# Moving the attention matmuls of a fused attention and two-layer kernel into shared places between the big products

## The chip, the cores and the metric

The kernel runs on one core of a Trainium2 chip. The metric is the device time of one execution in microseconds (us). Three runs of the kernel before gave 1043.35, 1043.79 and 1044.78 us; their median is 1043.79 us.

## What is computed

The reference does three things in a row, all in float32:

```
for c in range(24):                                  # chunks of 32 queries, each head
    scores = q_c @ concat(mem_k, k[c*32-16 : c*32+40]).T / 8
    a = exp(scores - max) ; a = a / (sum(a) + 1e-9)
    attn[c] = a @ concat(mem_v, v[same window])
x = attn                                             # 3072 tokens x 512
h = x @ w_in ; y = (h * sigmoid(h)) @ w_out          # 512 -> 2048 -> 512
logits = y @ w_gate + modality_bias ; e = argmax(logits)
out = softmax(logits)[e] * (relu(y @ w1[e]) @ w2[e]) # one of 8 experts per token
```

## The kernel before

The tokens are cut into 8 blocks of 384. Attention of a block works on four head pairs (`p` = 0 to 3). The first dense layer pair (here "the big products") works on a block in 16 steps `f`, one for each 128 columns of the 2048 wide hidden layer. The program overlaps blocks: the function `step(it, ...)`, written once for each engine, holds the 16 steps of the big products for block `it` (1 to 8 in this text), attention for the block that is processed next, and routing (gate, rank, list of tokens) for the block that has just ended. `it` = 1, 2, 7, 8 and 9 are written out; 3 to 6 are a hardware loop that runs twice over a body of two. "Block 4" below is the stretch of `it` = 4. Attention takes place in `it` = 1 to 7, routing in 2 to 9. Before `it` = 1, `start()` does the attention of the first block alone. After them come the expert tiles, which the change does not touch.

What one step `f` does, with the lines of the profile:

- **TensorE (PE).** `first_product(f)`, L1246, 12 matmuls of 384 columns (three products of high and low parts for each of four slices of 128). Then `second_product(f-2)`, L1260, 9 matmuls of 512 columns. Around these two stand the small ones: `scores(it, p)`, L1207, and `values(it, p)`, L1231, each 12 matmuls in the program (24 in the trace) that use 64 of the array's 128 columns; `transpose_p` L1217, `transpose_y` L1274, `logits` L1291 and `rank`, which use all 128.
- **ScalarE (ACT)**, in step `f`: after `first_product(f)` the exponential L730 and the addition of one L733 for the sigmoid; then the attention work of that step: `softmax_exp` L640, `spread_q` L633 (the q of a pair is spread into `q_bd`, which the scores read), `move_pt` L649 (transposed probabilities into `prob_bd`, which the values read), `move_x` L658 and L660 (the values' result into `x_raw` and `x_hi`); in step 1 the three moves `move_y` L667 of the finished block's result out of PSUM; and last `g_hi` L769, the rounding of the gated hidden columns of step f-1.
- **VectorE (DVE).** `softmax_in` in steps 0, 3, 6, 9, `softmax_out` in steps 1, 4, 7, 10, and in every step the reciprocal L897 and the product L904 (`g_raw`).
- **GpSimdE (POOL).** `g_lo` L558, the low part of the hidden columns, on which `second_product(f)` waits (two steps later on PE); `rest_of_x` L482, the low part of x; in `it` = 1 also the low parts of the weights, L526.
- **SyncE.** The loads of q, k and v of a pair, each waiting for the buffer of the pair two before.

The order on every engine is the order of the program text. A wait stands in front of the instruction that needs it and holds back all that follows on its engine. The order of the small matmuls in a step of PE is this, cut to what matters:

```
for f in range(FC):
    p, third = divmod(f, 3)
    if attn and f == 0 and not first: scores(it, 0)
    if attn and p + 1 < PAIRS and third == 2: scores(it, p + 1)
    first_product(it, f, par)
    ...                                   # logits in f = 5, 8, 11; rank in f = 14
    if attn and p < PAIRS and third == 2: transpose_p(it, p)
    if attn and 1 <= p <= PAIRS and third == 0: values(it, p - 1)
    second_product(..., g = f - 2)
```

So before, `scores` stand alone in steps 0, 2, 5 and 8, between a second and a first product, and `values` alone in steps 3, 6, 9 and 12, between a first and a second product.

Of the kernel before, what the change touches and what calls it, by code (L numbers as in the profile page):

```python
# [35 lines left out]
PAIRS = HEADS // 2  # L36
QUADS = CHUNKS // 4
KC = D // P
FC = D_FF // P
# [42 lines left out]
def program(nc, q_t, k_ctx, v_ctx, ids, w_in, w_out, w_gate, bias, w1, w2, out):  # L82
# [4 lines left out]
    with ctx:  # L87
# [358 lines left out]
        def _(eng):  # L446
# [31 lines left out]
            def rest_of_x(it, p, par):  # L478

                need(eng, l1_done, (it - 1) * FC)  # L480
                alone(eng, x_hi_done, it * PAIRS + p + 1)
                eng.tensor_tensor(x_lo[:, par, p, :], x_raw[:, :], x_hi[:, par, p, :].bitcast(F32), ALU.subtract)\  # L482
                   .then_inc(x_split, 1)
# [52 lines left out]
            def step(it, par, attn, ffn, route, ahead):  # L536
                for f in range(FC):
                    i = (it - 1) * FC + f
                    if attn and f % 3 == 0 and f >= 3 and f < 3 + 3 * PAIRS:
                        rest_of_x(it, f // 3 - 1, par)  # L540
                    if isinstance(it, int) and it == 1:
                        rest_of_first(first_pieces(f))
                    if isinstance(it, int) and it == BLOCKS and f == 2:

                        known.append(load_early(eng))
                        with eng.If(known[0] > 0):
                            blocks_listed(SURE)
                            for j in range(EARLY):
                                first_ids(j)
                    if isinstance(it, int) and it == BLOCKS and f == 5:  # L550
                        with eng.If(known[0] > 0):
                            for j in range(EARLY):
                                gather(j, j, SURE * BLOCK)
                    if ffn:

                        need(eng, l2_done, i - 1)
                        eng.wait_ge(g_hi_done, i + 1)
                        eng.tensor_tensor(g_lo[:, f % 2, :], g_raw[:, f % 2, :], g_hi[:, f % 2, :].bitcast(F32),  # L558
                                          ALU.subtract).then_inc(g_split, 1)
                    if route and f == FC - 2:  # L560
                        list_tokens(it, 0)
                    if route and f == FC - 1:
                        list_tokens(it, 1)
                        list_tokens(it, 2)

            steps(eng, start, step)


# [49 lines left out]
        def _(eng):  # L618
# [98 lines left out]
            def step(it, par, attn, ffn, route, ahead):  # L717
                for f in range(FC):
                    i = (it - 1) * FC + f
                    p, third = divmod(f, 3)  # L720
                    if isinstance(it, int) and it == 1:
                        round_first(first_pieces(f))
                    if ffn:

                        eng.wait_ge(l1_done, i + 1)
                        need(eng, g_done, i - 1)
                        if isinstance(i, int) and i == 0:

                            eng.wait_ge(zero_stored, 16)
                        eng.activation(sig[:, f % 2, :], h_bank[f % 2][:, 0:BLOCK], ACT.Exp, scale=-1.0)\  # L730
                           .then_inc(e_done, 1)
                        eng.wait_ge(e_done, i + 1)
                        eng.activation(sig[:, f % 2, :], sig[:, f % 2, :], ACT.Copy, bias=1.0).then_inc(d_done, 1)  # L733
                    if attn and p < PAIRS and third == 0:
                        softmax_exp(it, p)
                    if attn and p + 1 < PAIRS and third == 0:
                        spread_q(it, p + 1)
                    if ahead and f == FC - 3:
                        spread_q(it + 1, 0)
                    if attn and p < PAIRS and third == 2:  # L740
                        move_pt(it * PAIRS + p)
                    if attn and 1 <= p <= PAIRS and third == 0:
                        move_x(it, p - 1, par)
                    if route and f == LAG - 1:
                        for t in range(TT):
                            move_y(it, t)
                    for t in tiles_at(it, f, 4) if route else ():
                        move_yt(it, t)
                    if route and f == 12:
                        gate_exp(it)  # L750
                    if route and f == 14:
                        store_rows(it)
                    if isinstance(it, int) and it == BLOCKS and f == 2:
                        known.append(load_early(eng))
                    if isinstance(it, int) and it == BLOCKS and f in START_SLOTS:
                        j = START_SLOTS.index(f)
                        with eng.If(known[0] > 0):
                            round_rows(j, j, soon=True)
                    if isinstance(it, int):

                        n = (it - BLOCKS) * FC + f - PRELOAD
                        if 0 <= n < PER_EXPERT:
                            eng.wait_ge(e_loaded[n // PER_CHUNK], 16)
                            round_piece(piece(0, n))
                    if (ffn and not (isinstance(i, int) and i == 0)) or (route and not ffn and f == 0):

                        eng.wait_ge(g_done, i)
                        need(eng, l2_done, i - 2)
                        eng.activation(g_hi[:, 1 - f % 2, :], g_raw[:, 1 - f % 2, :], ACT.Copy).then_inc(g_hi_done, 1)  # L769

            steps(eng, start, step)


# [421 lines left out]
        def _(eng):  # L1195
# [146 lines left out]
            def step(it, par, attn, ffn, route, ahead):  # L1342
                for f in range(FC):
                    p, third = divmod(f, 3)
                    if attn and f == 0 and not (isinstance(it, int) and it == 1):
                        scores(it, 0)
                    if attn and p + 1 < PAIRS and third == 2:
                        scores(it, p + 1)
                    if ffn:
                        if isinstance(it, int) and it == 1:  # L1350

# [20 lines left out]
                    if attn and p < PAIRS and third == 2:  # L1372
# [1 line left out]

                            need(eng, yt_moved, (it - 2) * TT + p)
                        transpose_p(it, p)
                    if attn and 1 <= p <= PAIRS and third == 0:
                        if route:

                            need(eng, route_step, (it - 2) * ROUTE + (p == PAIRS))  # L1380
                        values(it, p - 1)
                    if ffn and f >= LAG:
                        g = f - LAG
                        if isinstance(it, int) and it == 1:
                            eng.wait_ge(lo_split, (g // PER_CHUNK * 2 + 1) * PER_CHUNK + g % PER_CHUNK + 1)
                        second_product((it - 1) * FC + g, g, it - 1)
# [140 lines left out]
```

## Time and profile before

| | before |
|---|---|
| median of 3 runs | 1043.79 us |
| span of the profiled execution, first to last instruction | 1038.6 us |
| around the span (median less span) | 5.2 us |
| PE busy | 977.9 us, 94% of the span |
| DVE, ACT, POOL busy | 634.9, 421.7, 302.2 us |
| mean granted TensorE clock | 0.981 |

The profile records one execution. Its span lies 5.2 us under the median of the runs; that rest is the launch and the end, outside the first and last instruction. PE's busy time is a sum of overlapping, modelled matmul durations: a busy PE can still lose time where the next matmul begins later than it could. So the starts in the timeline are what is to be read, not the busy share. The steps of the big products fill the span from about 36 us to about 685 us, the expert tiles the rest.

### The profile page before, as it was taken

What the parts mean: (1) busy time and instruction counts of PE and PEld (TensorE: products, weight loads), DVE (VectorE), ACT (ScalarE), POOL (GpSimd) and SP (SyncE); (2) the same over time, 40 slices, a digit from 0 to 9 for tenths busy, and PEclk for the clock granted to TensorE, in tenths of its full rate; (3) what the DMA queues carried; (4) which work ended last, traced back from release to release, by engine and by line L of the source; (5) the groups of instructions that cost most, each with busy time, mean ns of one, the idle gap of its engine ahead of it and who ended that gap; (6) DMA issues with size and microseconds to landing.
All of it is one profiled execution on the core that took longest, in us unless ns stands there. A gap on an engine that the chain in (4) does not pass through costs nothing.

```text
span 1038.6 us, 18384 instructions
## 1 busy us (share of the span) xinstructions
PE 977.9 (94%) x6148; PEld 841.2 (81%) x6149; DVE 634.9 (61%) x877; ACT 421.7 (41%) x856; POOL 302.2 (29%) x318
## 2 busy tenths in 40 slices
PE   4799999999999999999999999985999999999993
PEld 3688889888888888888988889864888888888872
DVE  4587887877877778887887777962532422222221
ACT  5666454454454354454454434441322322222220
POOL 4577222322322232232332232231222222222211
PEclk9799999999999999999999999997999999999997
DMA  7821021121212322111220012220511111111111
GB/s 277 304 78 54 24 76 46 63 66 50 70 39 77 61 49 76 55 54 40 85 57 20 1 47 87 72 73 21 194 53 53 33 41 41 41 41 41 41 41 33
DMA packets 31258, 69.36 MB, mean 67 GB/s; under 512 B 5343, under 2 KB 9439, under 8 KB 31168
## 3 DMA queue, kind: packets, MB, share of 16 engines
q1 hardware_dynamic: 22064, 48.29, 14.7%
q0 software_dynamic: 5904, 13.57, 4.3%
q10 hardware_dynamic: 3200, 6.34, 1.6%
q8 instruction: 51, 0.84, 0.4%
q14 instruction: 39, 0.32, 0.1%
HBM read 55.43 MB, written 13.02 MB: 66 GB/s over the span
## 4 chain that ended last, share of the span: by engine, by line
PE 86%; DVE 5%; DMA 3%; ACT 2%; issue 2%; POOL 1%; POOLq 0%; ACTq 0%; DVEq 0%
PE bank L1260 24%; PE bank L1246 24%; PE bank L1457 13%; PE bank L1326 13%; PE bank L1231 2%; PE bank L1207 2%; DVE sig L897 2%; PE bank L1468 2%; PE bank L1291 2%; DMA token_lists<-token,slot 1%; PE bank L1217 1%; PE bank L1315 1%; PE bank L1274 1%; DMA q_in<-q_t 1%; ACT q_bd L633 1%
## 5 line engine op out<-in xcount | busy, mean ns | idle before, releaser
L897 DVE RECIPROCAL sig<-sig 128x384 f32<-128x384 f32 x128 | 326.5, 2551 | 107.6 <-ACT sig L733 106.4
L558 POOL TENSOR_TENSOR g_lo<-g_raw,g_hi 128x384 fp32r<-128x384 f32 x128 | 129.5, 1012 | 425.5 <-ACT g_hi L769 396.2
L730 ACT ACTIVATE sig<-bank 128x384 f32<-128x384 f32 x128 | 62.8, 491 | 298.3 <-PE bank L1246 298.1
L1246 PE MATMUL bank<-x_hi,w_hi 128*128 128x384 f32 x512 | 177.9, 347 | 1.5 <-DVE g_raw L904 1.5
L1246 PE MATMUL bank<-x_lo,w_hi 128*128 128x384 f32 x512 | 172.3, 337 | 1.4 <-issue 1.4
L1246 PE MATMUL bank<-x_hi,w_lo 128*128 128x384 f32 x512 | 173.3, 338 | 0.0
L1260 PE MATMUL bank<-w_hi,g_hi 128*128 128x512 f32 x384 | 157.6, 410 | 5.0 <-POOL g_lo L558 4.7
L1260 PE MATMUL bank<-w_hi,g_lo 128*128 128x512 f32 x384 | 151.1, 394 | 0.0
L1260 PE MATMUL bank<-w_lo,g_hi 128*128 128x512 f32 x384 | 150.8, 393 | 0.0
L1246 PEld LDWEIGHTS bank<-x_hi,w_hi 128*128 128x128 f32 x512 | 96.7, 189 | 7.8 <-issue 1.1
L1246 PEld LDWEIGHTS bank<-x_lo,w_hi 128*128 128x128 f32 x512 | 96.7, 189 | 3.1
L1246 PEld LDWEIGHTS bank<-x_hi,w_lo 128*128 128x128 f32 x512 | 96.5, 188 | 1.5 <-issue 1.5
L1260 PEld LDWEIGHTS bank<-w_hi,g_hi 128*128 128x128 f32 x384 | 72.1, 188 | 21.9 <-POOL g_lo L558 6.7
L1260 PEld LDWEIGHTS bank<-w_hi,g_lo 128*128 128x128 f32 x384 | 72.0, 188 | 16.1
L1326 PE MATMUL bank<-w_hi,xs_hi 128*128 128x512 f32 x200 | 82.0, 410 | 1.1 <-issue 1.1
L1457 PE MATMUL bank<-w_hi,hid_hi 128*128 128x512 f32 x200 | 81.2, 406 | 1.8 <-DVE hid_lo L1037 1.5
L1260 PEld LDWEIGHTS bank<-w_lo,g_hi 128*128 128x128 f32 x384 | 72.3, 188 | 11.3
L1326 PE MATMUL bank<-w_lo,xs_hi 128*128 128x512 f32 x200 | 79.7, 398 | 0.0
L1326 PE MATMUL bank<-w_hi,xs_lo 128*128 128x512 f32 x200 | 79.7, 398 | 0.0
L1046 DVE TENSOR_SCALAR y_out<-bank,gate 128x512 f32<-128x512 f32 x25 | 18.8, 750 | 99.6 <-PE bank L1457 99.4
L1457 PE MATMUL bank<-w_lo,hid_hi 128*128 128x512 f32 x200 | 79.3, 396 | 0.0
L1457 PE MATMUL bank<-w_hi,hid_lo 128*128 128x512 f32 x200 | 79.2, 396 | 0.0
(167 smaller groups left out, 1399.9 us busy)
## 6 DMA issues: line engine op xcount, KB each, us to landing
k_in<-k_ctx SPq DMA_DIRECT2D x32, 384.0 KB, 4.2
v_in<-v_ctx SPq DMA_DIRECT2D x32, 384.0 KB, 3.3
w_raw<-w SPq DMA_DIRECT2D x8, 1024.0 KB, 5.4
token_rows<-y_sb ACTq DMA_DIRECT2D x8, 774.0 KB, 3.6
q_in<-q_t SPq DMA_DIRECT2D x32, 192.0 KB, 3.5
w_raw<-w_in SPq DMA_DIRECT2D x4, 1024.0 KB, 6.6
w_raw<-w_out SPq DMA_DIRECT2D x4, 1024.0 KB, 8.2
list_id<-token_lists POOLq DMA_DIRECT2D x28, 0.5 KB, 2.2
```

The lines of the kernel that those rows point to most:

```text
L558: eng.tensor_tensor(g_lo[:, f % 2, :], g_raw[:, f % 2, :], g_hi[:, f % 2, :].bitcast(F32), ALU.subtract).then_inc(g_split, 1)
L730: eng.activation(sig[:, f % 2, :], h_bank[f % 2][:, 0:BLOCK], ACT.Exp, scale=-1.0)\
L897: eng.reciprocal(s, s).then_inc(r_done, 1)
L1046: eng.tensor_scalar(y_out[:, i % 2, :], y_bank[0][:, :], gate[:, i % QUAD:i % QUAD + 1], None, ALU.mult)\
L1207: mm = eng.matmul(scores_of(it, p)[lo:lo + KEYS, (c // 2) * KEYS:(c // 2 + 1) * KEYS], q_bd[:, c, :], k_in[:, p % 2, c * KEYS:(c + 1) * KE ...
L1231: mm = eng.matmul(dst, v_in[:, p % 2, g * HEAD_DIM:(g + 1) * HEAD_DIM], prob_bd[:, g, :, :].rearrange("p t s -> p (t s)"), start=True, sto ...
L1246: mm = eng.matmul(h_bank[f % 2][:, 0:BLOCK], a, b, start=(k == 0 and n == 0), stop=(k == KC - 1 and n == 2))
L1260: mm = eng.matmul(y_bank[t][:, :], a, b, start=(f == 0 and n == 0), stop=(f == FC - 1 and n == 2))
L1291: mm = eng.matmul(o_bank[:, at:at + EXPERTS], y_t[:, t, k, :], wg[:, k, :], start=(k == 0), stop=(k == KC - 1))
L1326: mm = eng.matmul(up_bank(j, n)[:, :], a, b, start=(k == 0 and m == 0), stop=(k == KC - 1 and m == 2))
L1457: mm = eng.matmul(y_bank[0][:, :], a, b, start=(f == 0 and m == 0), stop=(f == FE - 1 and m == 2))
L1468: tr = eng.transpose(b[:, f * P:(f + 1) * P], hid[:, n * 512 + f * P:n * 512 + (f + 1) * P], ident[:, :])
```

## The change

`scores(it, p+1)` moves from step 3p+2 (ahead of the first product) to step 3p+1 (behind the first product), right behind `values(it, p-1)`, which moves from step 3p to step 3p+1. `scores(it+1, 0)` of the next block moves from its own step 0 to step 10 of the block before, behind `values(it, 2)`. With this `move_x` on ACT and `rest_of_x` on POOL move one step later too, and `spread_q(it+1, 0)` on ACT moves from step 13 to step 9. DVE's and SyncE's orders stay as they are. No work is added or taken away.

```diff
@@ POOL, step
-                    if attn and f % 3 == 0 and f >= 3 and f < 3 + 3 * PAIRS:
+                    if attn and f % 3 == 1 and f >= 4 and f < 4 + 3 * PAIRS:
                         rest_of_x(it, f // 3 - 1, par)
@@ ACT, step
-                    if ahead and f == FC - 3:
+                    if ahead and f == 3 * (PAIRS - 1):
                         spread_q(it + 1, 0)
                     if attn and p < PAIRS and third == 2:
                         move_pt(it * PAIRS + p)
-                    if attn and 1 <= p <= PAIRS and third == 0:
+                    if attn and 1 <= p <= PAIRS and third == 1:
                         move_x(it, p - 1, par)
@@ PE, step
-                    if attn and f == 0 and not (isinstance(it, int) and it == 1):
-                        scores(it, 0)
-                    if attn and p + 1 < PAIRS and third == 2:
-                        scores(it, p + 1)
                     if ffn:
...
                         transpose_p(it, p)
-                    if attn and 1 <= p <= PAIRS and third == 0:
+                    if attn and 1 <= p <= PAIRS and third == 1:
                         if route:
 
                             need(eng, route_step, (it - 2) * ROUTE + (p == PAIRS))
                         values(it, p - 1)
+                    if attn and p + 1 < PAIRS and third == 1:
+                        scores(it, p + 1)
+                    if ahead and p == PAIRS - 1 and third == 1:
+                        scores(it + 1, 0)
```

What this does to PE's order in step 4 of `it` = 2. Of before, the values stand in step 3, between a first and a second product (the scores of that pair come only in step 5):

```order
L1246 MATMUL bank<-x_hi,w_lo 128x384
L1231 MATMUL bank<-prob_bd,v_in 64x2x32 [waits x_hi_done,v_loaded0,pt_ready]
L1231 MATMUL bank<-prob_bd,v_in 64x2x32 x11
L1260 MATMUL bank<-w_hi,g_hi 128x512 [waits g_split]
L1260 MATMUL bank<-w_lo,g_hi 128x512
```

Of the change, step 4:

```order
L1246 MATMUL bank<-x_hi,w_lo 128x384
L1231 MATMUL bank<-prob_bd,v_in 64x2x32 [waits x_hi_done,v_loaded0,pt_ready]
L1231 MATMUL bank<-prob_bd,v_in 64x2x32 x11
L1207 MATMUL bank<-k_in,q_bd 64x64 [waits soft_step,k_loaded0,q_ready]
L1207 MATMUL bank<-k_in,q_bd 64x64 x11
L1260 MATMUL bank<-w_hi,g_hi 128x512 [waits g_split]
```

The scores now follow the values with nothing between, and both stand ahead of the second product.

The other place is the beginning of `it` = 2 on PE, from the last matmuls of step 1 to the second product of step 2. `g_split` is what POOL's `g_lo` signals. Of before:

```order
L1260 MATMUL bank<-w_hi,g_lo 128x512
L1207 MATMUL bank<-k_in,q_bd 64x64 [waits soft_step,k_loaded1,q_ready]
L1207 MATMUL bank<-k_in,q_bd 64x64 x11
L1246 MATMUL bank<-x_hi,w_hi 128x384 [waits g_done]
...
L1246 MATMUL bank<-x_hi,w_lo 128x384
L1217 MATMUL bank<-ident,prob 128x128 [waits pt_ready,soft_step]
L1217 MATMUL bank<-ident,prob 128x128 x2
L1260 MATMUL bank<-w_hi,g_hi 128x512 [waits y_moved,g_split]
```

Of the change, the scores stand ahead of the last second product of the block before:

```order
L1246 MATMUL bank<-x_hi,w_lo 128x384
L1207 MATMUL bank<-k_in,q_bd 64x64 [waits soft_step,k_loaded1,q_ready]
L1207 MATMUL bank<-k_in,q_bd 64x64 x11
L1260 MATMUL bank<-w_hi,g_hi 128x512 [waits g_split]
...
L1260 MATMUL bank<-w_hi,g_lo 128x512
L1246 MATMUL bank<-x_hi,w_hi 128x384 [waits g_done]
...
L1217 MATMUL bank<-ident,prob 128x128 x2
L1260 MATMUL bank<-w_hi,g_hi 128x512 [waits y_moved,g_split]
```

Between that second product and the next one (`y_moved,g_split`) there were the scores, a first product and the transposes; now there are only the last two.

## Rows read from the trace of the kernel before

**Rows 1.** The page: the span, and PE's busy time, share and instructions.

```profile
span 1038.6 us, 18384 instructions
...
PE 977.9 (94%) x6148; PEld 841.2 (81%) x6149; DVE 634.9 (61%) x877; ACT 421.7 (41%) x856; POOL 302.2 (29%) x318
```

**Rows 2.** Waits of PE, whole span: us in total, times, longest us.

```profile
PE bank L1260 <- POOL g_lo L558: 4.7, 4, 1.6
```

**Rows 3.** Timeline of PE, block 4, around scores: start us, us, what.

```profile
301.28 0.40 PE L1260 MATMUL bank<-w_lo,g_hi 128*128 128x512 f32 x1
301.51 0.40 PE L1260 MATMUL bank<-w_hi,g_lo 128*128 128x512 f32 x1
301.84 0.92 PE L1207 MATMUL bank<-k_in,q_bd 128*64 128x64 f32 x24
...
302.97 0.33 PE L1246 MATMUL bank<-x_lo,w_hi 128*128 128x384 f32 x1
```

**Rows 4.** The same scores, asked for a window that leaves out four matmuls.

```profile
302.00 0.75 PE L1207 MATMUL bank<-k_in,q_bd 128*64 128x64 f32 x20
```

**Rows 5.** Timeline of PE, block 4, around values (starts 310.34 to 311.18).

```profile
309.89 0.33 PE L1246 MATMUL bank<-x_lo,w_hi 128*128 128x384 f32 x1
310.07 0.34 PE L1246 MATMUL bank<-x_hi,w_lo 128*128 128x384 f32 x1
...
311.52 0.40 PE L1260 MATMUL bank<-w_lo,g_hi 128*128 128x512 f32 x1
```

**Rows 6.** Timeline of PE, start of the program, scores followed by values.

```profile
33.65 1.55 PE L1207 MATMUL bank<-k_in,q_bd 128*64 128x64 f32 x24 [2.17 <-ACT q_bd L633]
34.98 1.49 PE L1231 MATMUL bank<-prob_bd,v_in 128*64 128x64 f32 x24
...
36.89 0.52 PE L1246 MATMUL bank<-x_lo,w_hi 128*128 128x384 f32 x1
37.21 0.52 PE L1246 MATMUL bank<-x_hi,w_lo 128*128 128x384 f32 x1
```

**Rows 7.** Timeline of PE, steps 1 and 2 of block 4.

```profile
283.66 0.34 PE L1246 MATMUL bank<-x_hi,w_lo 128*128 128x384 f32 x1
284.04 0.50 PE L1260 MATMUL bank<-w_hi,g_hi 128*128 128x512 f32 x1
284.38 0.40 PE L1260 MATMUL bank<-w_lo,g_hi 128*128 128x512 f32 x1
...
287.46 0.34 PE L1246 MATMUL bank<-x_lo,w_hi 128*128 128x384 f32 x1
...
289.73 0.49 PE L1260 MATMUL bank<-w_hi,g_hi 128*128 128x512 f32 x1
```

**Rows 8.** Timelines of ACT and of POOL in the same stretch.

```profile
286.53 1.58 ACT L667 ACTIVATE y_sb<-bank 128x512 f32<-128x512 f32 x3 [1.45 <-PE bank L1260]
287.98 0.54 ACT L769 ACTIVATE g_hi<-g_raw 128x384 fp32r<-128x384 f32 x1
...
288.60 1.00 POOL L558 TENSOR_TENSOR g_lo<-g_raw,g_hi 128x384 fp32r<-128x384 f32 x1 [2.19 <-ACT g_hi L769]
```

**Rows 9.** Timeline of PE, step 2 of block 8, without scores and transposes.

```profile
614.09 0.34 PE L1246 MATMUL bank<-x_hi,w_lo 128*128 128x384 f32 x1
615.53 0.50 PE L1260 MATMUL bank<-w_hi,g_hi 128*128 128x512 f32 x1 [1.10 <-POOL g_lo L558]
```

**Rows 10.** PE in block 1, step 4, and ACT in block 2, step 0.

```profile
58.21 0.47 PE L1260 MATMUL bank<-w_hi,g_hi 128*128 128x512 f32 x1 [0.88 <-POOL g_lo L558]
...
118.26 0.53 ACT L640 ACTIVATE prob<-prob 128x384 f32<-128x384 f32 x1 [0.99 <-DVE prob L876]
```

**Rows 11.** POOL and PE in block 4, g_lo of step 7 and its product.

```profile
324.11 1.01 POOL L558 TENSOR_TENSOR g_lo<-g_raw,g_hi 128x384 fp32r<-128x384 f32 x1 [4.97 <-ACT g_hi L769]
...
327.41 0.50 PE L1260 MATMUL bank<-w_hi,g_hi 128*128 128x512 f32 x1
```

**Rows 12.** Windows, all engines, around Rows 9; PEclk is the value before 0.00.

```profile
612.00:616.00 4.00, 2.90 (x16) 2.49 (x15) 2.92 (x3) 3.17 (x7) 0.99 (x1) 1.00 0.00 0
```

## The prediction

> **What bounds the kernel now.** I read the page first. PE is busy 94% of a span of 1038.6 us [rows 1], and the chain of waits is almost all PE. Next, PE's waits: in the blocks it hardly ever stands idle, its waits for `g_lo` are 4.7 us in the whole span [rows 2]. So only two things can change the time: how many microseconds PE's own stream of matmuls takes, and whether a short wait appears or goes. Both are too small for the sums of a view, so I read starts in the timeline of block 4 (277 to 359 us; blocks 3, 5 and 6 read alike, 2 and 7 nearly so).
>
> **Two pitches and the price of a visit.** A matmul of the second product begins 0.23 us after the one before it [rows 3], one of the first product 0.17 to 0.18 us [rows 5]. From the last second-product matmul at 301.51 to the second matmul of the first product at 302.97 it is 1.46 us, with the scores between [rows 3]. Without them it would be 0.23 + 0.17 = 0.40. The scores cost 1.05 us of PE. For the values it is 310.07 to 311.52, 1.45 less 0.40: again 1.05 [rows 5]. Of that, how much is work? Twenty of the 24 matmuls take 0.75 us, and a single one lasts 0.22, so ten pairs begin within 0.53: nine gaps of 0.059. Twelve pairs are 0.71 us [rows 4]. The other 0.34 is what it costs to go from full-width matmuls to half-width ones and back: a late first start, a late and longer first matmul behind.
>
> **Term 1, merged visits.** In block 1 there are 7 visits (scores of pair 0 are in the start), in blocks 2 to 7 eight each: 55. After the change there are five in each of the seven blocks: step 1 (scores alone), steps 4, 7, 10 (values and scores; in block 7 step 10 has values alone) and step 13 (values alone): 35. Twenty visits less at 0.34: **6.8 us less**, if going from values to scores costs nothing. The trace has that join in the start, in the other direction and at the lower clock: values begin 1.33 us after the scores before them [rows 6]. There 24 matmuls alone are busy 1.55 us with a last one of 0.31, so 1.24 from first to last start; the join takes 0.09, about one gap between pairs there (1.24 / 11 = 0.11). I take zero for it; the other end, a join as dear as 0.34, is a rival. For the range I allow 0 to 0.1 us each, 0 to 2 us.
>
> The Trainium skill, "TensorEngine Tiling (Array Packing)", Key Properties, says that changing the tiling mode drains TensorE and changing the tile alone doesn't. By "TensorE: Matmul & The Clock Gate", Single matmul latency, the fixed part of an isolated warm matmul is 166 ns; an estimate of two drains a visit from it would be 0.33 us, 6.6 us for twenty, and nothing for the join. The rows at the lower clock agree on the join.
>
> **Term 2, a wait that goes.** In step 1 of block 4 the last second product of block 3 begins late. From 283.66 to 284.38 it is 0.72 us where 0.17 + 0.23 = 0.40 would do: 0.32 lost, waiting for `g_lo` [rows 7]. The change puts the scores of 1.05 us in front of it. The chain to this `g_lo` is on ACT (step 0: sigmoid, softmax_exp, spread_q, g_hi). It starts with the end of the first product of step 0, and both this and the product's deadline come 1.05 us earlier since scores left step 0; then the scores add 1.05 to the deadline. So the wait goes, in blocks 3 to 7, where it is 0.25 to 0.40: **1.6 us less**. In block 2 it is larger (1.3) and stays: there ACT waits for DVE in step 0 [rows 10], which is counted from the block before and doesn't come earlier.
>
> **Term 3, a wait that comes.** This is where I see the price. In step 1 ACT does three `move_y`, which need the last second product, and behind them `g_hi` of step 0, then POOL `g_lo`, then the second product of step 2. In block 4: product begins 284.04 [rows 7], moves 286.53, `g_hi` 287.98, `g_lo` 288.60 to 289.60 [rows 8], product 289.73 [rows 7]. The chain needs 5.6 us from product to product (289.60 and 0.05 less 284.04). PE meanwhile had the second product (9 × 0.23 = 2.08, and 0.11 for its longer first matmul), the scores (1.05), the first product and the transposes. These last two take 2.27 us from the second matmul of the first product to 289.73, and 0.17 before it: 2.44, of which some 0.08 is waiting already [rows 7]. So PE had 5.6 us of work over a chain of 5.6: just covered. After the change the scores stand ahead of it and PE has 2.08 + 0.11 + 2.36 = 4.55. It will wait 5.6 - 4.55 = 1.05 us. Block 8, which has no scores there, shows this already: from 614.09 to 615.53 where 0.17 would do, 1.27 us lost [rows 9]; with the transposes of some 0.27 before it that is 1.0. Six blocks (2 to 7) at 1.03 are 6.2; 0.5 of it (0 to 0.18 a block) is there already: **5.7 us more**.
>
> **Term 4, block 1.** In step 4 PE waits for `g_lo` of step 2, idle 0.88 [rows 10] and 1.05 by starts. This `g_lo` is late because `move_x` stood before `g_hi` on ACT in step 3, and that moves away; besides, values and scores (1.76) now stand before the product. I count the 1.05 and 0.15 of a like one in step 7: **1.2 us less**.
>
> **Edits at nothing.** `move_x` in step 4, 7, 10 is behind values that end about when ACT is through with its sigmoid; `g_hi` behind it has 1.76 us more before its product. `rest_of_x` on POOL stands behind the same `g_lo` as before, and x is needed only at the next block. The values no longer cover steps 3, 6, 9, 12: there `g_lo` of step 7 is ready at 325.12 and its product begins at 327.41, so 2.3 us of slack [rows 11] become 1.2. `spread_q` for the scores ends on ACT in step 3p, the scores stand a first and a second product later. Loads of v wait for the values and hold q and k behind them: they come one step later, two steps before use. If one of these covers were gone, the price would be that shortfall at 3 to 4 places in each block.
>
> **Sum.** 6.8 + 1.6 + 1.2 - 5.7 = 3.9 us less. Against the profiled span: 1034.7. Around the span lie 5.2 us, so the median goes from 1043.8 to **1039.9 us**, 0.4% faster. The forecast's own range: 2 us for the joins, 0.7 for block 1, 1 for the new wait (0.9 to 1.2 each), and about 1 for where the loop's instructions are fetched: 1038.0 to 1043.3.
>
> **Rivals.** (a) *The join costs as much as a change of width.* Place: between values and scores, 20 places; price 0.34 each. Term 1 falls to zero and 1.6 + 1.2 - 5.7 leaves 2.9 us more: 1046.7. It decides from a join of 0.20 us on (3.9 / 20). For: nothing at the full clock shows this join, and three waits stand in it. Against: rows 6. (b) *The new wait doesn't come* and all of the gain stays: 9.6 less, 1034.2. For: PE has hidden this chain so far. Against: block 8 shows it bare. (c) *A cover goes in steps 3, 6, 9, 12*: 24 places at 0.1 to 0.2 us, 2.4 to 4.8 more, about 1043.5, no change that can be told. Against: 1.2 us of slack left. (d) *The new waits bring the clock down.* A half-clock stretch as in the start has matmuls every 0.32 us for 0.17 [rows 6], nine of them 1.3 us; at six blocks 8.1 us, so 4.2 more than before: 1048.0. Against: the wait of 1.27 us in block 8 left the granted clock at 1.00, that is 2.4 GHz, which PE had reached after long busy blocks [rows 12].
>
> The skill's page on TensorE, in its table on why this matters, warns that idle gaps between bursts of matmuls take the clock back down, which is what (d) says; the trace disagrees for a gap of this size.
>
> **How the numbers follow.** Forecast 0.73, (a) 0.07, (b) 0.07, (c) 0.11, (d) 0.02. A measurement of this kernel can tell 0.2%, 2.1 us, from no change. The forecast's range reaches a little over 1041.7, so 0.12 of its chance is "same": faster 0.61 + 0.07 and a little of (c), 0.70; same 0.20; slower 0.10. The range for 8 in 10 takes in the forecast's own, most of (c) and a part of (b): 1035.8 to 1043.6.
>
> **What would show it.** Right: in the timeline L1231 x24 followed by L1207 x24 0.8 us after it in steps 4, 7, 10, and the pair of visits 1.76 us long; at the start of blocks 2 to 7 a second product that waits about 1.0 us for `g_lo` behind the transposes, 6 entries more in PE's waits; the late product in step 1 gone in blocks 3 to 7; a block of the loop body about 0.4 us shorter. Wrong: a gap between values and scores of over 0.1 us; no wait in step 2; new waits of PE in other steps; a clock under 1.00 between 60 and 690 us.

## The result and the profile after

Before 1044.83 us (median of 20 runs, 1042.42 to 1046.49), after 1043.28 us (20 runs, 1041.16 to 1045.42), on one chip. The ratio is 0.9986, with a 95% interval of 0.9979 to 0.9992: 1.5 us, 0.14%, faster, where 3.9 us were forecast. That is inside the 0.2% which the prediction called no change. Two more comparisons, on another chip and a third, gave 0.9990 (0.9981 to 0.9998) and 0.9988 (0.9978 to 0.9997). In every run that has both numbers, the time lies 1.5 to 1.7 us above the span. So the 5.2 us around the span of before, which stood above as launch and end, are some 1.6 us of that and a profiled execution 3.6 us quicker than the median. The difference that was forecast doesn't depend on it.

The page of the changed kernel: the span, the engines, and the chain that ended last.

```profile
span 1040.2 us, 18384 instructions
...
PE 970.7 (93%) x6148; PEld 841.0 (81%) x6149; DVE 626.5 (60%) x877; ACT 420.4 (40%) x856; POOL 301.5 (29%) x318
...
PE 78%; issue 6%; DVE 6%; DMA 4%; ACT 2%; POOL 2%; POOLq 0%; ACTq 0%; DVEq 0%
```

PE is busy 7.2 us less than in [rows 1], about the price of twenty visits. Its waits, in us in total, times, and the longest:

```profile
PE bank L1315 <- DMA xs<-token_rows,list_id: 14.0, 1, 14.0
...
PE bank L1260 <- POOL g_lo L558: 9.5, 9, 1.5
...
PE bank L1246 <- issue: 2.3, 2, 1.8
PE bank L1246 <- DVE g_raw L904: 2.1, 3, 1.0
```

The wait for `g_lo` has doubled against [rows 2], from 4 times to 9: six of step 2 in blocks 2 to 7 have come, the one of block 1 has gone. The first line is a single wait for a gather after the blocks. It was 10.8 us in the profiled execution of before, and 10.4 and 10.6 us in two other profiled executions of the changed kernel, so it says nothing of the change that its first profile has 14.0. But it is why the profiled span of after is 1.6 us longer though the median is 1.5 us shorter. I therefore compare the attention blocks alone, by starts of the same matmuls. From the second matmul of the first product in step 2 of block 1 to the last matmul of the second product it is 641.70 us before (44.75 to 686.45) and 640.19 us after; the two ends of after in the timeline of PE:

```profile
44.88 0.34 PE L1246 MATMUL bank<-x_lo,w_hi 128*128 128x384 f32 x1
...
685.07 0.39 PE L1260 MATMUL bank<-w_hi,g_lo 128*128 128x512 f32 x1
```

This 1.5 us less is also what the medians say. The same difference taken at the second matmul of the first product in single steps (after minus before, us, both counted from that first row) shows where it comes and goes:

```
block   step 1   step 2   step 3   step 6   step 9   step 12  step 14
  1      0.00     0.00     0.01    -1.43    -2.04    -1.34    -1.34
  2     -2.37    -2.35    -1.34    -1.71    -2.06    -1.37    -0.57
  3     -1.62    -2.01    -0.71    -1.08    -1.43    -0.74    -0.71
  4     -1.76    -2.10    -0.88    -1.25    -1.60    -0.91    -0.90
  5     -1.34    -1.69    -0.63    -0.99    -1.35    -0.65    -0.63
  6     -1.68    -2.00    -0.72    -1.09    -1.44    -0.75    -0.74
  7     -1.79    -2.01    -0.78    -1.15    -1.50    -1.51    -1.51
```

Some entries hold work that stands one step earlier or later (1.05 us of a visit), so only differences across whole merges count. Each merge gives 0.35 to 0.37 us (steps 3 to 6, 6 to 9 in blocks 2 to 7); step 1 to 2 gives 0.22 to 0.39 us in blocks 3 to 7; and step 2 to 3 takes 1.01 to 1.30 us back in each of blocks 2 to 7.

The timeline of PE in block 4, for [rows 3, 5, 7]: scores, the second product of step 15, the transposes and the second product of step 2; then a merged visit in step 4.

```profile
282.29 0.92 PE L1207 MATMUL bank<-k_in,q_bd 128*64 128x64 f32 x24
283.14 0.50 PE L1260 MATMUL bank<-w_hi,g_hi 128*128 128x512 f32 x1
...
287.42 0.49 PE L1217 MATMUL bank<-ident,prob 128*128 128x128 f32 x3
288.98 0.49 PE L1260 MATMUL bank<-w_hi,g_hi 128*128 128x512 f32 x1 [1.07 <-POOL g_lo L558]
...
297.68 0.34 PE L1246 MATMUL bank<-x_hi,w_lo 128*128 128x384 f32 x1
297.95 0.92 PE L1231 MATMUL bank<-prob_bd,v_in 128*64 128x64 f32 x24
298.69 0.87 PE L1207 MATMUL bank<-k_in,q_bd 128*64 128x64 f32 x24
299.49 0.50 PE L1260 MATMUL bank<-w_hi,g_hi 128*128 128x512 f32 x1
299.83 0.40 PE L1260 MATMUL bank<-w_lo,g_hi 128*128 128x512 f32 x1
```

From 297.68 to 299.83 it is 2.15 us; less the 0.40 us that the two would be apart anyway, the pair of visits costs 1.75 us, which is 1.05 + 0.71 and nothing for the join. And the second product of step 15 now begins right behind the scores, without a wait, but the one of step 2 waits. ACT and POOL in the same stretch, for [rows 8]:

```profile
285.79 1.58 ACT L667 ACTIVATE y_sb<-bank 128x512 f32<-128x512 f32 x3 [2.34 <-PE bank L1260]
287.23 0.54 ACT L769 ACTIVATE g_hi<-g_raw 128x384 fp32r<-128x384 f32 x1
...
287.85 0.99 POOL L558 TENSOR_TENSOR g_lo<-g_raw,g_hi 128x384 fp32r<-128x384 f32 x1 [2.70 <-ACT g_hi L769]
```

One wait was in no part of the prediction: block 2, first product of step 13, PE and then DVE (start us, us):

```profile
179.59 0.40 PE L1260 MATMUL bank<-w_hi,g_lo 128*128 128x512 f32 x1
180.53 0.44 PE L1246 MATMUL bank<-x_hi,w_hi 128*128 128x384 f32 x1 [0.55 <-DVE g_raw L904]
```

```profile
175.49 1.00 DVE L937 COPY first_hot<-chosen 1x8 f32<-1x8 f32 x1
...
177.05 0.14 DVE L942 TENSOR_SCALAR first_id<-first_id 1x1 f32<-1x1 f32 x1
177.33 2.55 DVE L897 RECIPROCAL sig<-sig 128x384 f32<-128x384 f32 x1
179.92 0.56 DVE L904 TENSOR_TENSOR g_raw<-bank,sig 128x384 f32<-128x384 f32 x1
```

In block 2 alone DVE has five more small operations (L937 to L942, 1.7 us from first start to last end) ahead of the silu of step 11. The first product of step 13 needs the bank that this silu reads. Values of 1.05 us in step 12 used to cover that.

### The profile page after: what moved, and what is told of

It reads as the page before. It is cut to its first block, busy times and chain, and to the rows that moved or that the text cites. A ratio compares the mean times of both kernels' runs of the same rounds, so it can differ in the third digit from the quotient of the medians.

```text
span 1040.2 us, 18384 instructions
## 1 busy us (share of the span) xinstructions
PE 970.7 (93%) x6148; PEld 841.0 (81%) x6149; DVE 626.5 (60%) x877; ACT 420.4 (40%) x856; POOL 301.5 (29%) x318
## 4 chain that ended last, share of the span: by engine, by line
PE 78%; issue 6%; DVE 6%; DMA 4%; ACT 2%; POOL 2%; POOLq 0%; ACTq 0%; DVEq 0%
PE bank L1260 21%; PE bank L1246 21%; PE bank L1457 13%; PE bank L1326 12%; DMA token_lists<-token,slot 3%; DVE sig L897 2%; PE bank L1231 2%; PE bank L1468 2%; PE bank L1291 2%; PE bank L1207 2%; PE bank L1315 1%; POOL g_lo L558 1%; DMA q_in<-q_t 1%; PE bank L1217 1%; POOL token_lists L490 1%
## 5 line engine op out<-in xcount | busy, mean ns | idle before, releaser
L1246 PE MATMUL bank<-x_hi,w_hi 128*128 128x384 f32 x512 | 175.2, 342 | 2.7 <-DVE g_raw L904 2.1
```

The costliest lines, as they stand in the source:

```text
L1246: mm = eng.matmul(h_bank[f % 2][:, 0:BLOCK], a, b, start=(k == 0 and n == 0), stop=(k == KC - 1 and n == 2))
```

## The experiments

The baselines differ a little by chip, so each experiment is read by its ratio to the kernel before on its own chip. "In the blocks" is the stretch defined above, in the profiled execution.

**1. g_hi first in step 1.** The suspect is the order on ACT: three `move_y` of 1.58 us stand ahead of the `g_hi` for which the chain waits.

```diff
 (step of ACT)
-                    if route and f == LAG - 1:
-                        for t in range(TT):
-                            move_y(it, t)
...
                         eng.activation(g_hi[:, 1 - f % 2, :], g_raw[:, 1 - f % 2, :], ACT.Copy).then_inc(g_hi_done, 1)
+                    if route and f == LAG - 1:
+                        for t in range(TT):
+                            move_y(it, t)
```

> The change, and on ACT in step 1 the rounding g_hi of step 0 now stands ahead of the three move_y, so the chain to the second product of step 2 no longer waits for the last second product. Theory A (merged visits gave their 7.1 us; the wait in step 2 is 1.2 us in each of blocks 2 to 7 and took 7.1 back): the idle entries of PE before L1260 for g_lo in step 2 go, also the 1.3 us in block 8, so about 8.4 us less than the change, 1034.9 us. Theory B (the wait is 0.95 net as forecast, and the merged visits gave only half of their price): 5.7 + 1.3 = 7.0 less, 1036.3. If another thing holds the product of step 2 (transposes, DVE): no gain, 1043.

Measured: 1032.18 us (1029.62 to 1034.09) against 1040.87, ratio 0.992 (0.9903 to 0.9936): 8.7 us less than before and, by the ratios, some 7 less than the change. In the blocks it is 631.5 us, 8.7 less than the change. A had 8.4 and B 7.0: the medians lie at B's number and the blocks at A's. What decides between the two is the price of the merged visits, in experiment 3. PE's waits for `g_lo` fall from 9 to 2, and the transposes in block 4 are followed by their product at once:

```profile
PE bank L1260 <- POOL g_lo L558: 2.4, 2, 1.6
```

```profile
284.68 0.49 PE L1217 MATMUL bank<-ident,prob 128*128 128x128 f32 x3
284.93 0.48 PE L1260 MATMUL bank<-w_hi,g_hi 128*128 128x512 f32 x1
```

By starts, each of blocks 2 to 7 gains 1.0 to 1.5 us from step 2 to step 3 against the change, 7.5 us in all. So the wait of step 2 is the price of the change, and the order on ACT is its cause. It goes in block 8 too (1.33 us), where the kernel before had it already.

**2. The same move in the kernel before.**

> The kernel before with the same edit on ACT. Both theories: 1.3 us in block 8 and 0.5 us in blocks 2 to 7, where the chain was just covered: 1.8 us less, 1043.0. The distance from this run to the one with the change and the same edit is what merged visits and the wait gone from step 1 are worth without the new wait: 8.1 us in theory A, 6 or less in theory B.

Measured: 1039.0 us, ratio 0.9982 (0.9973 to 0.9991), 1.9 us less, and 2.1 less in the blocks. The move is worth about 2 us without the merged visits; with them it is some 7 us by the medians and 8.7 in the blocks. The difference, 5 to 6.6 us, is what the change pays through this order. From this kernel to experiment 1, on the same chip, it is 6.8 us by the medians and 8.1 us in the blocks (639.6 to 631.5), where A had 8.1 and B 6 or less: the trace is at A's value, the medians lie between the two.

**3. The merges undone.** Scores of pairs 2 and 3 and of the next block go back to the start of the following step: 20 visits more. The scores of pair 1 stay in step 1, so the chain of the boundary is as in the change.

```diff
 (step of PE, ahead of the first product)
+                    if attn and 1 <= p and p + 1 < PAIRS and third == 2:
+                        scores(it, p + 1)
+                    if ahead and p == PAIRS - 1 and third == 2:
+                        scores(it + 1, 0)
...
-                    if attn and p + 1 < PAIRS and third == 1:
-                        scores(it, p + 1)
-                    if ahead and p == PAIRS - 1 and third == 1:
-                        scores(it + 1, 0)
+                    if attn and p == 0 and third == 1:
+                        scores(it, 1)
```

> The change, but the scores that stood right behind values (pairs 2, 3 and the next block's pair 0) stand half a step later, behind the second product, so twenty visits are separate again; scores of pair 1 stay in step 1. Theory A: 20 x 0.355 = 7.1 us more than the change, 1050.4 (slower than before by 5.6). Theory B: 3.5 more, 1046.8.

Measured: 1047.83 us, ratio 1.0063 (1.0049 to 1.0078): 7.0 us more than before, some 8 more than the change by the ratios, 8.8 in the blocks. PE's busy time on the page is 11.2 us more than the change's. Each undone merge costs 0.35 us by starts, 7.0 for twenty. The other 1.8 us come at one place, between blocks 4 and 5, of which more below. A holds, B is out.

**4. The second scores back in step 2.** If the scores in front of the second product of step 15 are what makes PE late, putting them behind it should win nearly everything.

```diff
 (step of PE)
+                    if attn and f == 2:
+                        scores(it, 1)
                     if ffn:
...
-                    if attn and p + 1 < PAIRS and third == 1:
+                    if attn and 1 <= p and p + 1 < PAIRS and third == 1:
```

> The change, with scores of pair 1 alone back at the start of step 2, between the last second product and the first product. They cover the chain over move_y again, the wait in step 1 for g_lo of step 15 comes back (0.33 in blocks 3 to 7). Theory A: 7.1 less, 1.7 more, so 5.4 less than the change: 1037.9. Theory B: 5.7 less, 1.7 more: 1039.3.

Measured: 1038.58 us, ratio 0.9977 (0.9968 to 0.9986), 2.3 us less than before, some 0.9 less than the change (1.1 in the blocks). My expectation missed by more than 4 us. Its PE waits 7 times for `g_lo`, 6.6 us in all. In block 4 of this kernel, the second product of step 15, and ACT ahead of it:

```profile
284.24 0.50 PE L1260 MATMUL bank<-w_hi,g_hi 128*128 128x512 f32 x1 [0.42 <-POOL g_lo L558]
```

```profile
279.75 0.49 ACT L730 ACTIVATE sig<-bank 128x384 f32<-128x384 f32 x1 [2.80 <-DVE g_raw L904]
280.28 0.53 ACT L733 ACTIVATE sig<-sig 128x384 f32<-128x384 f32 x1
281.07 0.53 ACT L640 ACTIVATE prob<-prob 128x384 f32<-128x384 f32 x1 [0.27 <-DVE prob L876]
281.50 1.06 ACT L633 ACTIVATE q_bd<-q_in 64x384 f32<-64x384 f32 x2
282.58 0.53 ACT L769 ACTIVATE g_hi<-g_raw 128x384 fp32r<-128x384 f32 x1
```

The wait of step 1 is back: in block 4 the product begins at 284.24, 0.75 us behind a matmul of the first product at 283.49, where 0.17 would do: 0.58 us lost. `g_hi` of step 15 stands behind the exponential and the spreading of q. So the boundary is one chain: this `g_hi`, `g_lo`, second product of step 15, three `move_y`, `g_hi`, `g_lo`, second product of step 2. One visit of scores covers one half of it only; the kernel before had two there, one in step 0 and one in step 2. Against the change this gives 0.5 us in blocks 3, 4, 6 and 7 and 0.7 in block 5, where I had counted 0.9 (1.2 less 0.33).

In block 2 it costs 1.5 us against the change, where I had counted 1.2 less. The wait of step 1 is 2.15 us there, and behind it the clock falls. The product and a matmul behind it in the timeline, and the window (us, busy times of PE, PEld, DVE, ACT, POOL, then PEclk, DMA share, GB/s):

```profile
120.71 0.50 PE L1260 MATMUL bank<-w_hi,g_hi 128*128 128x512 f32 x1 [2.15 <-POOL g_lo L558]
...
123.01 0.63 PE L1260 MATMUL bank<-w_hi,g_hi 128*128 128x512 f32 x1
123.43 0.63 PE L1260 MATMUL bank<-w_lo,g_hi 128*128 128x512 f32 x1
```

```profile
120.00:124.00 4.00, 3.29 (x9) 2.47 (x9) 3.90 (x6) 0.45 (x1) 0.66 (x1) 0.66 0.00 0
```

The matmuls follow each other every 0.42 us instead of 0.23, at a granted clock of 0.66 over the window, that is in part at 1.2 GHz. This is rival (d), at a wait twice as long as the one forecast.

**5. The boundary undone, the merges kept.** Both scores of the boundary go where the kernel before has them: step 0 and step 2.

```diff
 (step of PE, ahead of the first product)
+                    if attn and f == 0 and not (isinstance(it, int) and it == 1):
+                        scores(it, 0)
+                    if attn and f == 2:
+                        scores(it, 1)
...
-                    if attn and p + 1 < PAIRS and third == 1:
+                    if attn and 1 <= p and p + 1 < PAIRS and third == 1:
                         scores(it, p + 1)
-                    if ahead and p == PAIRS - 1 and third == 1:
-                        scores(it + 1, 0)
```

> The changed kernel with the first scores of a block back at the start of its step 0 and its second scores at the start of step 2, where the kernel before has them; values stay in steps 4, 7, 10, 13 and the scores of pairs 2 and 3 stay merged. Theory A (merges pay 0.355 us each, and the boundary between blocks is where the change loses): against the change six merges undone, 2.1 more; the waits in step 2 of six blocks gone, 7.1 less; the small waits in step 1 of five blocks back, 1.7 more: 3.3 less than the change, 4.8 less than the kernel before, ratio to it about 0.9954. Rival B (the merges of pairs 2 and 3 and the later values have a hidden loss of their own in the middle of a block, which the wait in step 2 only seemed to explain): less than 2 us better than the kernel before, with waits of PE in steps 4 to 13 of blocks 3 to 7.

Measured: 1035.64 us, ratio 0.9946 (0.9933 to 0.9959), 5.6 us less than before, with 3 waits for `g_lo` (3.9 us). A holds and is a little too small (it had 4.8); 0.6 us of the excess comes between blocks 4 and 5, where this kernel loses nothing against before. The middle of a block has no hidden loss.

**6. g_hi of step 15 first, on top of experiment 4.** This tests the account of the miss.

```diff
 (step of ACT, behind the two activations of sig)
+                    if f == 0 and ((ffn and not (isinstance(i, int) and i == 0)) or (route and not ffn)):
+                        last_g_hi(i, f)
                     if attn and p < PAIRS and third == 0:
                         softmax_exp(it, p)
...
                     if (ffn and not (isinstance(i, int) and i == 0)) or (route and not ffn and f == 0):
...
+                        if f:
+                            last_g_hi(i, f)
```

`last_g_hi` holds the two waits and the `g_hi` that stood at the end of the step; for the other steps it stays there.

> The kernel with the second scores back in step 2 (0.8 us less than the change, where 5.4 were expected), and besides ACT makes g_hi of the last step of a block in step 0 ahead of softmax_exp and spread_q, not behind them. Theory A (the boundary is one chain: this g_hi, g_lo, the second product of step 15 in step 1, three move_y, g_hi, g_lo, the second product of step 2; without scores in step 1 its first half is bare by 0.6 us because g_hi stands behind 1.6 us of softmax_exp and spread_q on ACT): the wait in step 1 goes in blocks 3 to 7, 0.6 us each, that is 3 us less, and in block 2, where it is 2.3 us, at least half goes: 4 to 5 us less than without this move, 5 to 6 less than the kernel before less what the wait in step 2 keeps (0.1 each): ratio to it about 0.994. Rival B (the wait in step 1 has another cause, such as the number of buffers or DVE): the wait in step 1 stays at 0.6 us and the ratio at 0.9977. Rival C (softmax_exp and spread_q come 0.5 us later and make the scores in step 2 wait): the gain of the step-1 waits is taken back before the scores.

Measured: 1031.99 us, ratio 0.9904 (0.989 to 0.9918): 9.2 us less than before, nearly 7 less than without the move. ACT in block 4 now has `g_hi` 0.96 us behind the start of its sigmoid (274.48 to 275.44) in place of 2.83 (279.75 to 282.58), and PE no longer waits in step 1 there, and only 0.1 us in step 2:

```profile
274.48 0.49 ACT L735 ACTIVATE sig<-bank 128x384 f32<-128x384 f32 x1 [2.80 <-DVE g_raw L910]
275.01 0.53 ACT L738 ACTIVATE sig<-sig 128x384 f32<-128x384 f32 x1
275.44 0.51 ACT L690 ACTIVATE g_hi<-g_raw 128x384 fp32r<-128x384 f32 x1
```

```profile
283.63 0.49 PE L1223 MATMUL bank<-ident,prob 128*128 128x128 f32 x3
283.97 0.49 PE L1266 MATMUL bank<-w_hi,g_hi 128*128 128x512 f32 x1
```

B and C are out. The gain is larger than I expected because in block 2 the wait of 2.15 us goes altogether and the fall of the clock with it: 3.9 us by starts; blocks 3, 4, 6 and 7 give 0.7 each.

**7. The first choice later.** Experiment 1, and the five operations L937 to L942 behind the silu of step 12.

```diff
 (step of DVE)
                     if ffn:
                         silu(i, f)
+                    if isinstance(it, int) and it == 2 and route and f == 12:
+                        first_choice()
...
```

> The changed kernel with g_hi ahead of the three move_y in step 1 (alone: 8.7 us less than the kernel before, ratio 0.992), and the five small operations of block 2's routing that read the first choice moved on DVE from step 11 to behind the silu of step 12. Theory A (with the values gone from step 12 these five make g_raw of step 11 late for the first product of step 13, 0.7 us once): 0.7 us less than with g_hi first alone, ratio to the kernel before about 0.9913, and no idle time of PE before the first product of step 13 of block 2. Rival B (the whole routing on DVE is too long there, not these five): the wait stays or moves to step 14, ratio 0.992.

Measured: 1031.75 us, ratio 0.9904 (0.989 to 0.9918). The wait before step 13 of block 2 is gone (PE's waits for L904 of DVE go from 3 times and 2.0 us to 2 times and 1.5 us), and up to block 5 this kernel is 0.7 us ahead of experiment 1. In the blocks it is 631.9 us and not less than experiment 1's 631.5, because its clock fell between blocks 4 and 5 (below). The intervals of the two overlap, so the 0.7 us is shown by the trace only.

**8. All three moves.**

> The changed kernel with all three moves: g_hi ahead of the three move_y in step 1, the five first-choice operations behind the silu of step 12 in block 2, and g_hi of the last step of a block in step 0 ahead of softmax_exp and spread_q on ACT. Theory A (each move takes away one wait of its own; the third has only the wait of block 2 in step 1 left to take, about 0.75 us by starts, since scores cover it in blocks 3 to 7): 0.7 less than with the first two (ratio 0.9904), 0.9897. Rival B (softmax_exp behind g_hi comes 0.5 us later and holds up what DVE and ACT do in step 1): the same as with two, or waits for scores or transposes appear and it is 1 us slower.

Measured: 1029.89 us (1029.03 to 1030.76), ratio 0.9895 (0.9878 to 0.9911), 11.2 us less than before: the fastest version. Only one wait for `g_lo` is left, at the end of the blocks (1.3 us).

**9 and 10. The changed kernel again, twice.**

> The changed kernel itself once more, beside the next three and the kernel before on one chip. The first comparison found it 1.5 us (0.14%) faster. Theory A (the merged visits give 7.1, the wait in step 2 of blocks 2 to 7 takes about 7.1 of it and the small terms leave 1.5): the ratio is 0.9986 again, within 0.0008. Rival B (the small gain hangs on the chip or on the latency of transfers): another ratio, 0.996 or 1.000. In the timeline of block 4 both want the same wait of about 1.07 us for g_lo in step 2.

> The changed kernel a third time, beside the first line on one chip. Its two profiled executions differ in one place: between the blocks 4 and 5, where the loop is fetched again, one lost 1.6 us more than the other by starts. Theory A (the length of this stall varies from execution to execution of one program): here between 1.9 and 3.6 us again, with the same waits of 1.0 to 1.3 us in step 2. Rival B (it depends on the chip): this time at one of the two values and the ratio to the kernel before 0.9986 or 0.999 with it.

Measured: 1040.48 us against 1041.21 and 1039.84 against 1041.05, the two ratios given at the top. The small gain repeats on each chip. The waits in step 2 are there every time (9 waits, 9.7 and 9.8 us). The stall between blocks 4 and 5 does vary from execution to execution, as A had it.

**What happens between blocks 4 and 5.** There the hardware loop takes its second turn, and PE stands idle twice with nothing that the profile can name but "issue". PE in the profiled execution of the first repeat (experiment 9):

```profile
358.13 0.43 PE L1246 MATMUL bank<-x_hi,w_hi 128*128 128x384 f32 x1 [0.41 <-issue]
...
361.25 0.48 PE L1246 MATMUL bank<-x_hi,w_lo 128*128 128x384 f32 x1 [1.99 <-issue]
361.53 0.52 PE L1246 MATMUL bank<-x_hi,w_hi 128*128 128x384 f32 x1
361.85 0.52 PE L1246 MATMUL bank<-x_lo,w_hi 128*128 128x384 f32 x1
...
364.30 0.41 PE L1260 MATMUL bank<-w_hi,g_lo 128*128 128x512 f32 x1
```

The window there, and the same one in the change's first profile:

```profile
360.00:364.00 4.00, 2.75 (x9) 2.55 (x9) 1.14 (x3) 0.23 (x1) 0.00 (x0) 0.61 0.06 4
```

```profile
360.00:364.00 4.00, 3.43 (x17) 2.93 (x17) 1.42 (x3) 1.84 (x4) 0.00 (x0) 1.00 0.00 0
```

After the stall the matmuls start 0.32 us apart, 0.52 long, at a granted clock of 0.61 over the window: the clock went from 2.4 to 1.2 GHz, and by 364.30 the matmuls have their full pitch again. From 361.25 to 364.30 it is 3.05 us; the same ten matmuls take 1.74 us from the first start to the last in the change's first profile (360.57 to 362.31): 1.3 us lost. The Trainium skill, "TensorE: Matmul & The Clock Gate", Why this matters for your kernels, warns of idle gaps between bursts. These rows agree that such a gap can take the clock down, but the gaps here, 0.41 and 1.99 us, are shorter than the one that its table names; the measurement decides. For the same reason the 1.27 us of [rows 9, 12] spoke neither for that table nor against it.

The longer of the two stalls is 1.35 us in the profile of before, 1.06 in experiment 2 and 1.20 in experiment 5, which have scores at the head of step 0. It is 1.61 to 2.04 us in the nine without scores there (the change three times, experiments 1, 3, 4, 6, 7, 8). So the change goes with a longer stall: in its first profile this one is 0.4 us longer than in that of before. Why the scores at the head matter wasn't tried. In five of these nine executions the clock fell behind it (experiments 3, 6, 7, 8 and 9) and cost 0.2 to 1.3 us over those ten matmuls; it did not in the other four, and both sides have a stall of 2.04 us (experiments 1 and 8). So the length alone doesn't decide it. How often it falls when no profile is taken is not known.

## Why the prediction was wrong in size

**Term 1, merged visits: right.** 6.8 us forecast; twenty times 0.355 by starts is 7.1, and PE is busy 7.2 us less. The join is free, so rival (a) is out.

**Term 2, the wait in step 1 of blocks 3 to 7: right.** 1.6 us forecast; the table has 0.39 + 0.34 + 0.35 + 0.32 + 0.22 = 1.6.

**Term 3, the wait in step 2: right in kind and place, 1.4 us too small.** The table has 1.01 + 1.30 + 1.22 + 1.06 + 1.28 + 1.23 = 7.1 us, where 5.7 were forecast. The step that failed is "the chain needs 5.6 us from product to product". In block 4 it is now 283.14 to 288.98, 5.84 us; PE's own 4.55 us was right (283.14 to 287.42, and 0.27 for the transposes), and 5.84 - 4.55 less the 0.08 that was there is 1.21. Of the 0.23 us too little, 0.08 is from `g_lo` to its product: I had taken 0.05 from block 8, but for this product inside the loop it is 0.13 to 0.14 (289.60 to 289.73 stood in [rows 7, 8]). 0.20 is from the start of the last second-product matmul to the first `move_y`: 0.71 us now (285.08 to 285.79), 0.51 before (286.02 to 286.53).

This 0.20 goes with how barely the scores cover the wait of step 1. In blocks 3, 4, 6 and 7 of the change and of experiment 1, `g_lo` of step 15 ends only 0.35 to 0.42 us ahead of its product, and from the last start to `move_y` it is 0.2 to 0.3 us longer than in before. In block 5 `g_lo` ends 0.8 us ahead, and the distance is 0.59 us, as in before. Experiment 8 has the scores in the same place but an early `g_hi`; its `g_lo` ends 2.3 us ahead of the product at 278.89, and from the last start (280.84) to `move_y` it is 0.51 us. The `g_lo` of the change and of experiment 8, and the latter's `move_y`, block 4:

```profile
281.72 1.01 POOL L558 TENSOR_TENSOR g_lo<-g_raw,g_hi 128x384 fp32r<-128x384 f32 x1 [4.00 <-ACT g_hi L769]
```

```profile
275.59 1.01 POOL L558 TENSOR_TENSOR g_lo<-g_raw,g_hi 128x384 fp32r<-128x384 f32 x1 [2.12 <-ACT g_hi L690]
...
281.35 1.58 ACT L667 ACTIVATE y_sb<-bank 128x512 f32<-128x512 f32 x3 [1.74 <-PE bank L1268]
```

So the scores ahead of the product don't make the 0.20 by themselves, and term 2's "the wait goes" was true of PE's starts but left this remainder. How a product released so narrowly comes to hand on its result later stays open. Without scores ahead of the product the chain is 5.67 us (experiment 5, 280.88 to 286.55) and 5.58 us (experiment 6, 278.39 to 283.97).

**Term 4, block 1: right.** 1.2 us forecast, about 1.3 measured. The table has -1.34 at step 12, where three merges (1.07 us less) and the scores of the next block done ahead (1.05 us more) about cancel.

**"Edits at nothing": wrong in two places.** "The values no longer cover steps 3, 6, 9, 12": that held for `g_lo` in every block, but I looked at block 4 alone and at one releaser. In block 2, step 12, the cover was over `g_raw`, and it cost 0.8 us (table, step 12 to 14, against 0.03 in block 3). This is akin to rival (c), with another buffer and at one place in place of 24. And with the scores gone from step 0 the stall of the loop's second turn is longer, some 0.6 us with what lies around it (experiment 5, which puts them back, doesn't have it); my range had 1 us for it, the sum nothing.

**The sum:** -7.1 - 1.6 - 1.3 + 7.1 + 0.8 + 0.6 = -1.5 us.

**The rivals.** (b) was out: the wait came in all six blocks. (d) did not come where I put it: behind the waits of 1.0 to 1.3 us in step 2 the matmuls keep their full pitch. But the clock does fall behind a wait of 2.15 us (experiment 4) and at the loop's stall, a place that I had not named: in one of three profiled executions of the change, for 1.3 us. The sign was right, and the range of 1035.8 to 1043.6 holds both the median of 1043.28 and what the ratio makes of the baseline of three runs (1043.79 × 0.9986 = 1042.3), but "faster by over 0.2%" had 0.70 and the outcome is "same".

## What to carry to other kernels

Where one engine is busy 94% of the time, work that is moved is also cover that is moved. Merging visits gained 7 us as forecast; taking the merged work from the block boundary gave it all back through one serial chain over three engines (ACT, POOL, PE). The repair cost nothing: the short operation for which another engine waits goes ahead of the long ones on ACT's queue (7 to 8.7 us less with the change, about 2 without).

A cover must be looked up in each block that is written out differently, and for each releaser, not for one typical block; and a chain's hops should be measured in the copy of the code (here inside the loop) where they will stand bare.

## What the runs showed of the hardware

- Going from values to scores, both of 64 columns, costs nothing at the full clock; going between these and the full-width matmuls costs 0.35 us a visit.
- From the end of `g_lo` to the product that waits for it, it is 0.05 to 0.06 us in blocks 2, 7 and 8, which are written out. In the loop (blocks 3 to 6) it is 0.05 us as well for the product of step 15, but 0.13 to 0.14 us for the one of step 2, which also waits for `y_moved`. Why was not tried.
- Where the loop takes its second turn PE stalls twice for "issue", 0.4 to 0.6 and 1.1 to 2.0 us, and the same program lost its clock behind it in one profiled execution of three (granted clock 0.61 from 360 to 364 us); behind a wait of 2.15 us for a semaphore it fell as well (0.66 from 120 to 124 us).
- The first of the five first-choice operations on DVE took 1.00 us in step 11 and 0.15 us behind the silu of step 12, on eight elements either way; why was not tried.
